# Four edits where attention hands over to the first expert: the end of a block, a token table, the order of one product, the place of a routing

**Trace summary.** How to read it: one execution, slowest core, us unless ns; L and a number is a source line. 1 busy time by engine, 2 the same in 40 slices (tenths; PEclk the granted TensorE clock), 3 DMA queues, 4 the chain that set the end, 5 groups by cost and what they waited for, 6 DMA issues and landing times.

```text
span 878.4 us, 17489 instructions
## 1 busy us (share of the span) xinstructions
PE 840.3 (96%) x6605; PEld 786.6 (90%) x6605; DVE 491.3 (56%) x1617; ACT 342.7 (39%) x815; POOL 299.7 (34%) x306
## 2 busy tenths in 40 slices
PE   6999999962899999999999999999999999999997
PEld 6999999962898998999899988998998999899986
DVE  6667676756765475565547443656475575642111
ACT  5666666631432432443243224332533433243222
POOL 1323233421423523532352335224423522442223
PEclk9999999985899999999999999999999999999999
DMA  6766566512503220430322030403220440421000
GB/s 153 170 149 159 149 156 153 138 28 66 147 9 96 66 83 1 124 109 13 104 74 68 1 97 28 122 12 113 73 59 1 124 120 1 123 74 49 1 1 36
DMA packets 117252, 71.42 MB, mean 81 GB/s; under 512 B 61616, under 2 KB 103600, under 8 KB 117168
## 3 DMA queue, kind: packets, MB, share of 16 engines
q1 hardware_dynamic: 114192, 60.85, 25.7%
q0 software_dynamic: 2976, 9.44, 3.4%
HBM read 60.83 MB, written 9.44 MB: 80 GB/s over the span
## 4 chain that ended last, share of the span: by engine, by line
PE 72%; DVE 4%; POOL 1%; DMA 1%; issue 1%; ACT 0%; SPq 0%; DVEq 0%; POOLq 0%; ACTq 0%
PE hp L1190 12%; PE hp L1191 11%; PE hp L1192 11%; PE acc L1260 8%; PE acc L1262 8%; PE acc L1261 8%; PE acc L1190 4%; PE acc L1192 3%; PE acc L1191 3%; PE rt L1144 2%; DVE wa_l L1552 1%; PE rt L1157 0%; DVE test L1414 0%; DVE test L1410 0%; DMA wa_raw<-in_moe_w_dram 0%
## 5 line engine op out<-in xcount | busy, mean ns | idle before, releaser
L1120 POOL TENSOR_TENSOR h_l<-h_raw,h_h 128x256 fp32r<-128x256 f32 (+1 forms) x128 | 115.3, 901 | 263.9 <-ACT h_h L1371 263.8
L1621 DVE TENSOR_TENSOR h_raw<-hp,gate 128x256 f32<-128x256 f32 (+1 forms) x128 | 58.5, 457 | 182.2 <-ACT gate L1363 181.3
L1190 PE MATMUL hp<-xy_h,res_h 128*128 128x256 f32 (+1 forms) x512 | 154.0, 301 | 0.0
L1191 PE MATMUL hp<-xy_l,res_h 128*128 128x256 f32 (+1 forms) x512 | 151.4, 296 | 0.0
L1192 PE MATMUL hp<-xy_h,res_l 128*128 128x256 f32 (+1 forms) x512 | 151.2, 295 | 0.0
L1108 POOL TENSOR_TENSOR wb_l<-wb_raw,wb_h 128x512 fp32r<-128x512 f32 x64 | 85.5, 1337 | 131.6 <-ACT wb_h L1311 131.6
L1363 ACT ACTIVATE gate<-hp 128x256 f32<-128x256 f32 (+1 forms) x128 | 52.6, 411 | 196.7 <-PE hp L1192 194.7
L1260 PE MATMUL acc<-res_h,h_h 128*128 128x512 f32 x288 | 116.7, 405 | 0.0
L1262 PE MATMUL acc<-res_h,h_l 128*128 128x512 f32 x288 | 113.5, 394 | 0.0
L1261 PE MATMUL acc<-res_l,h_h 128*128 128x512 f32 x288 | 113.5, 394 | 0.0
L1190 PEld LDWEIGHTS hp<-xy_h,res_h 128*128 128x128 f32 x512 | 96.5, 188 | 3.6
(11 more groups left out here) (217 smaller groups left out, 1725.9 us busy)
## 6 DMA issues: line engine op xcount, KB each, us to landing
wa_raw<-in_moe_w_dram SPq DMA_DIRECT2D x64, 256.0 KB, 3.4
wb_raw<-in_moe_w_dram SPq DMA_DIRECT2D x64, 256.0 KB, 3.2
q_rows<-in_q_dram SPq DMA_DIRECT2D x32, 128.0 KB, 3.6
k_rows<-in_k_dram SPq DMA_DIRECT2D x32, 128.0 KB, 3.0
v_rows<-in_v_dram SPq DMA_DIRECT2D x32, 128.0 KB, 2.4
stage<-in_moe_w_in_dram SPq DMA_DIRECT2D x8, 512.0 KB, 4.8
x_rows<-x_rows_sb SPq DMA_DIRECT2D x16, 256.0 KB, 4.1
stage<-in_moe_w_out_dram SPq DMA_DIRECT2D x8, 512.0 KB, 4.7
```

The source lines that it names most:

```text
L1120: pool.tensor_tensor(h_l[:, cols], h_raw[:, cols], h_h[:, cols].bitcast(FP32), ALU.subtract).then_inc(g_low, 1)
L1190: nc.tensor.matmul(out_, weights_h, cols_h, start=start, stop=False)
L1191: nc.tensor.matmul(out_, weights_h, cols_l, start=False, stop=False)
L1621: nc.vector.tensor_tensor(h_raw[:, h_cols(s, f)], hp[(A_NO[s, f] - 1) % 2][:, 0:width], gate[:, 0:width], ALU.mult).then_inc(g_done, 1)
```

**Starting point.**

| | before |
|---|---|
| time, median of 3 (lowest to highest) | 881.72 us (881.48 to 883.21) |
| profiled execution: time, span | 880.12 us, 878.4 us |
| TensorE matmul busy | 840.3 us, 96% of the span |
| TensorE busy in 180.00 to 192.50, 192.50 to 221.30 | 8.30 us, 8.94 us |
| TensorE busy in 221.30 to 224.40, 224.40 to 230.00 | 3.07 us, 5.60 us |
| TensorE busy in 230.00 to 240.00, 240.00 to 250.00, 250.00 to 262.00 | 9.62 us, 7.92 us, 12.00 us |
| granted clock in 192.50 to 224.40, from 224.40 on | 0.50, 1.00 |

**Computes.**

```python
x = attention(q, k, v)            # 4 batches x 8 heads x 576 x 64, causal window of 128, ALiBi bias
x = x.transpose(0, 2, 1, 3).reshape(2304, 512)
# capacity routing: 8 experts, 288 tokens each
logits = x @ w_gate
for idx in np.argsort(-logits.flatten()):
    tok, e = idx // 8, idx % 8
    if assigned[tok] < 0 and counts[e] < 288:
        assigned[tok] = e; counts[e] += 1
for e in range(8):
    mask = assigned == e
    out[mask] = np.maximum(x[mask] @ w1[e], 0) @ w2[e]      # 512 -> 1024 -> 512
h = out @ w_in                                             # 512 -> 2048
return (h * sigmoid(h)) @ w_out                            # 2048 -> 512
```

**Modification.** SyncE ends the attention block without waiting for the stores of x; GpSimd waits for them ahead of its first gather, and `rows` and two of three `out_rows` now lie in `x_rows`, which is kept. For the first expert `in_block` is made ahead of `onehot`, and ScalarE makes the second half of `token_parts`. The last piece of the first expert's rows is announced in two halves, and the first tile's product runs the four high by high products, then the four of the low weights, then the four of the low inputs. The first four hooks of the second routing move one slot back.

```diff
             store_x(NG - 1)
-            for pair in range(PAIRS):
-                sp.wait_ge(x_stored[pair], 2 * 16 * B)
...
-HOOK_LIST = {_j: [FIRST[2 * _j - 2] + _n for _n in ((9, 10, 12, 13) if _j == 1 else (8, 9, 12, 13))
+HOOK_LIST = {_j: [FIRST[2 * _j - 2] + _n for _n in ((10, 11, 13, 14) if _j == 1 else (8, 9, 12, 13))
                   + (16, 20, 24, 25, 28, 29, 32, 35, 39)] for _j in range(1, E)}
...
-        rows = sb("rows", [GT, GR, DM])
-        out_rows = sb("out_rows", [P, COLS // P, DM])
+        rows = keep["x_rows"][0:GT, 0:GR, :]
+        out_rows = [keep["x_rows"][:, GR, :], keep["x_rows"][:, GR + 1, :], sb("out_rows", [P, DM])[:]]
...
                 if j >= 1:
                     pool.wait_ge(xt_done, DC * j)
+                else:
+                    for stored in keep["x_stored"]:
+                        pool.wait_ge(stored, 2 * 16 * B)
...
+                    if j == 0:
+                        pe.wait_ge(parts_known, 1)
                     for t in range(NT):
                         last = nc.tensor.matmul(rt[:, 0:2 * BLOCKS], test[:, BLOCK * t:BLOCK * t + P],
                                                 token_parts[:, t, :], start=(t == 0), stop=(t == NT - 1))
...
+            def first_tile(out_, cols):
+                for n, (weights, inputs) in enumerate(((wa_h[0], xy_h), (wa_l[0], xy_h), (wa_h[0], xy_l))):
+                    for c in range(DC):
+                        if n == 0:
+                            pe.wait_ge(x_high, c + 1)
+                        elif n == 2:
+                            pe.wait_ge(x_low, c + 1)
+                        last = nc.tensor.matmul(out_, weights[:, P * c:P * (c + 1)], inputs[:, c, cols],
+                                                start=(n == 0 and c == 0), stop=(n == 2 and c == DC - 1))
+                last.then_inc(a_done, 1)
...
                 pe.wait_ge(wa_low, w + 1)
+                if w == 0:
+                    first_tile(hp[(no - 1) % 2][:, 0:CAP], cols)
+                    return
...
+                    if a == GR - 1 and c % 2 == 1:
+                        last.then_inc(xt_done, 2)
                 if a < GR - 1:
                     last.then_inc(piece_turned, 1)
-                else:
-                    last.then_inc(xt_done, DC)
...
+            act.wait_ge(blocks_known, 1)
+            act.wait_ge(init_seq, 3)
+            nc.scalar.activation(token_parts[:, :, BLOCKS:2 * BLOCKS], in_block, ACT.Copy, scale=part_no[:, 0:1]
+                                 ).then_inc(parts_known, 1)
             high_a(0)
             high_a(1)
...
-            act.wait_ge(xt_done, DC)
             for c in range(0, DC, 2):
+                act.wait_ge(xt_done, c + 2)
...
                     block_now = step(nc.vector.tensor_scalar(slot_block[:], slot[:], 5, None, ALU.arith_shift_right))
+                    need(block_now)
+                    if j == 0:
+                        nc.vector.tensor_tensor(
+                            in_block, slot_block[:, :, None].to_broadcast([P, NT, BLOCKS]),
+                            iota_row[:, None, 0:BLOCKS].to_broadcast([P, NT, BLOCKS]), ALU.is_equal
+                        ).then_inc(blocks_known, 1)
...
-                    nc.vector.tensor_scalar(token_parts[:, :, BLOCKS:2 * BLOCKS], in_block, part_no[:, 0:1], None,
-                                            ALU.mult).then_inc(dve_part, 1)
+                    if j == 0:
+                        last.then_inc(dve_part, 1)
+                    else:
+                        step(last)
+                        nc.vector.tensor_scalar(token_parts[:, :, BLOCKS:2 * BLOCKS], in_block, part_no[:, 0:1], None,
+                                                ALU.mult).then_inc(dve_part, 1)
```

More of the change, by code:

```diff
@@ L99, in gated_attention_moe @@
             "ident": sb("ident", [P, P]),
+            "x_rows": sb("x_rows_sb", [P, TB, DM]),
+            "x_stored": [ctx.enter_context(nc.semaphore(f"x_stored{i}")) for i in range(PAIRS)],
             "logits": sb("logits", [P, NT, E]),
@@ L125, in _ @@
         def _(sp):
+            for stored in keep["x_stored"]:
+                sp.wait_ge(stored, 2 * 16 * B)
             sp.dma_start(debug[0], x_dram).then_inc(s, 16)
@@ L208, in attention @@
     ident, logits, res_h, res_l = keep["ident"], keep["logits"], keep["res_h"], keep["res_l"]
+    x_rows, x_stored = keep["x_rows"], keep["x_stored"]
     with ExitStack() as ctx:
@@ L232, in attention @@
         rden = [sb(f"rden{i}", [P, 4]) for i in range(2)]
-        x_rows = sb("x_rows_sb", [P, TB, DM])
         xT = sb("xT", [P, TB * P])
@@ L271, in attention @@
         rank_seq = sem("rank_seq")
-        x_stored = [sem(f"x_stored{i}") for i in range(PAIRS)]
         staged = [sem(f"staged{i}") for i in range(2)]
@@ L994, in experts @@
         x_high, x_low = sem("x_high"), sem("x_low")
+        blocks_known, parts_known = sem("blocks_known"), sem("parts_known")
         piece_turned, piece_high = sem("piece_turned"), sem("piece_high")
@@ L1100, in store @@
                     pool.indirect_dma_start(
-                        out=out, in_=out_rows[:, t, :], in_offset=None,
+                        out=out, in_=out_rows[t], in_offset=None,
                         out_offset=bass.IndirectOffsetOnAxis(ap=out_tokens[:, n:n + 1], axis=0)
@@ L1332, in copy_out @@
                         act.wait_ge(scattered, 16 * TILES_OUT[k])
-                    nc.scalar.activation(out_rows[:, t, :], acc[t][:], ACT.Copy).then_inc(out_even, 1)
+                    nc.scalar.activation(out_rows[t], acc[t][:], ACT.Copy).then_inc(out_even, 1)
             act.wait_ge(ones_ready, 1)
             nc.scalar.activation(sig_warm[:], ones[:, 0:1], ACT.Sigmoid)
+            act.wait_ge(blocks_known, 1)
+            act.wait_ge(init_seq, 3)
+            nc.scalar.activation(token_parts[:, :, BLOCKS:2 * BLOCKS], in_block, ACT.Copy, scale=part_no[:, 0:1]
+                                 ).then_inc(parts_known, 1)
             high_a(0)
@@ L1496, in after @@
                     block_now = step(nc.vector.tensor_scalar(slot_block[:], slot[:], 5, None, ALU.arith_shift_right))
+                    need(block_now)
[5 more added lines that the diff above has]
+                    else:
+                        block_now = step(nc.vector.tensor_tensor(
+                            in_block, slot_block[:, :, None].to_broadcast([P, NT, BLOCKS]),
+                            iota_row[:, None, 0:BLOCKS].to_broadcast([P, NT, BLOCKS]), ALU.is_equal))
                     need(row_now)
@@ L1500, in after @@
                         iota_row[:, None, :].to_broadcast([P, NT, BLOCK]), ALU.is_equal))
[L1501 to L1504, removed]
+                    if j == 0:
+                        dve.wait_ge(blocks_known, 1)
+                    else:
+                        need(block_now)
                     need(new_now)
                     step(nc.vector.tensor_tensor(new[:], new[:], above[:], ALU.add))
-                    need(block_now)
-                    step(nc.vector.tensor_tensor(token_parts[:, :, 0:BLOCKS], in_block,
-                                                 tile_base[:, :, None].to_broadcast([P, NT, BLOCKS]), ALU.mult))
-                    nc.vector.tensor_scalar(token_parts[:, :, BLOCKS:2 * BLOCKS], in_block, part_no[:, 0:1], None,
-                                            ALU.mult).then_inc(dve_part, 1)
+                    last = nc.vector.tensor_tensor(token_parts[:, :, 0:BLOCKS], in_block,
+                                                   tile_base[:, :, None].to_broadcast([P, NT, BLOCKS]), ALU.mult)
+                    if j == 0:
+                        last.then_inc(dve_part, 1)
+                    else:
+                        step(last)
+                        nc.vector.tensor_scalar(token_parts[:, :, BLOCKS:2 * BLOCKS], in_block, part_no[:, 0:1], None,
+                                                ALU.mult).then_inc(dve_part, 1)
                 elif h == CLOSE[j] + 1:
@@ L1571, in copy_out @@
                         dve.wait_ge(scattered, 16 * TILES_OUT[k])
-                    nc.vector.tensor_copy(out_rows[:, t, :], acc[t][:]).then_inc(out_odd, 1)
+                    nc.vector.tensor_copy(out_rows[t], acc[t][:]).then_inc(out_odd, 1)
             reached_now = step(nc.vector.memset(reached[:], 0.0))
```

**After the run.** The edit hardly moved the run time (-0.19%).

| | before | after |
|---|---|---|
| time, median of 22 runs each (lowest to highest) | 882.15 us (879.64 to 883.27) | 880.38 us (879.57 to 881.11) |
| ratio after to before | | 0.9981, 95% interval 0.9975 to 0.9988 |
| profiled execution: time, span | 880.12 us, 878.4 us | 879.57 us, 877.8 us |
| SyncE's wait for the stored x | 3.2 us | none |
| GpSimd's first instruction of the second block | 192.49 | 191.74 |

The change made the kernel 1.8 us faster, 0.19%. The runs of the kernel before spread over 3.6 us, twice what the change is worth, and those of the changed kernel over 1.5 us, so one pair of profiles doesn't explain the medians.

The account below looks back on a forecast made before the run. The prediction took TensorE, 96% busy, to bound the kernel, with losses mostly where attention hands over to the first expert. Terms 0.75 + 0.15 + 0.85 + 0.6 = 2.35 us gave 879.4 us, range 878.0 to 881.3.

Parts of the forecast that it names:

- The moved hooks: Second routing: a6 runs in TensorE's 2.2 us gap, 1.1 us sooner; 0.5 us comes back at slot 16; 0.6 us net.
- SyncE's wait at the end of the attention: Attention's end: without the wait for stored x, VectorE is last and the next block begins sooner; saves 0.75 us.
- The half table on ScalarE: First expert's token table: half moves from VectorE to idle ScalarE, and earlier `in_block` pays some 0.1 us; 0.15 us net.
- The first product from the high halves: First expert's first tile: starts just behind TensorE's counts, near 220.45 instead of 221.33, not behind the low half; 0.85 us.
- the granted clock should rise as much earlier as dense work begins earlier: TensorE's clock, 0.50 until 224.40, rises earlier by as much as dense work does; nothing added for it.
- a way to the other side: Clock rises no earlier, first tile gains half; fourth test late at slot 16 holds dense layers over 3 us: 883.5 us.

**Why the time fell by 1.8 us and not by 2.35.**

The main cause of the gain, as far as the runs show it, is one that the forecast didn't have: the changed kernel is mostly free of a fall of TensorE's clock that most executions of the kernel before have. In the kernel before, TensorE stood idle for 2.2 us near 240 us, and in three of four traces with that idle stretch its granted clock fell to 0.50 (1.2 GHz) 0.3 to 0.6 us after it, for some 3.4 us of dense products: the way from the first second-layer tile to the first dense tile then took 26.9 us instead of 25.4. The moved hooks shorten the stretch to 1.65 us (the clock fell in two of five traces). With the moved hooks alone the fall cost only some 0.7 us more (26.25 against the 25.6 of the changed kernel), for TensorE would have waited for the thresholds in part of that time. The other trace with the fall, 26.4, is of the kernel with one weight split later, which has no such wait, so it doesn't give this price.

Filling the idle stretch of the kernel before with products that nobody reads, without any edit of the change, gave 880.22 us, ratio 0.9978 (0.9966 to 0.9989). The products let no later work start sooner, and yet the kernel gained 2 us: so idleness there costs the kernel before something near the change's whole gain. That it does so through the clock shows in the mean granted clock of the timed runs. In the traces only executions without the fall reach 0.980. With the idle products 6 of 8 runs of the kernel before do, without them 1 of 66, and of the changed kernel 16 of 22. And with such products in both kernels, the one before and the changed one, the times are the same, 880.22 us (ratios of 0.9978 and 0.9982, with intervals some 2 us wide).

How the gain divides is only estimated: weighting the traces' distances, (25.4 + 3/4 of 1.5) against (25.6 + 2/5 of 0.7), gives the moved hooks 0.7 us. The change without them measured 0.9992 (0.9983 to 1.0), they alone 0.9992 (0.9982 to 1.0002), so about 0.7 us for each part, neither clear of nothing by much. The moved hooks don't keep the clock up by themselves either: with them alone none of 11 runs lies at 0.980 or more, with the other three edits alone 1 of 12, with all four 16 of 22. These runs come from different chips, and why both parts are needed stays open.

That the total came out near the forecast is in part luck: the 0.75 us for SyncE's wait are mostly absent, the early start won half, and the clock near 240, which stood in no term, made up for part of them.

The Trainium skill, "TensorE: Matmul & The Clock Gate", section "What's actually happening", says that the monitor behind the clock runs free of the kernel, so that the point where the clock changes varies between executions. The traces agree: the same kernel had its rise 3.1, 4.8 and 4.5 us behind the first product, and its fall in two profiles of three. The page puts the variation at 0.5 us to either side; measured from the first product it was 1.7 us from one end to the other.

Point by point:

- **SyncE's wait at the end of the attention, forecast at 0.75 us: wrong, though the first two profiles differ by just this (192.49 and 191.74).** It was read from the one execution in which the stores took 3.2 us and the block started 1.31 us behind VectorE. In the five other traces that keep the wait it lasted 1.3 to 1.5 us, and the stores landed in time (the block started 0.66 to 0.67 us behind VectorE, the same as without the wait), and the changed kernel with the wait put back took 879.99 us, ratio 0.9978, not longer than the changed kernel. The new wait ahead of the gather was free, as said.
- **The half table on ScalarE, forecast at 0.15 us: right.** The start of the counts over the table moved by 0.92 us, 0.17 more than the block's start.
- **The first product from the high halves, forecast at 0.85 us: near at its start, half of it at its end.** It moved by 1.63 us in all where 0.75 + 0.15 + 0.85 = 1.75 was forecast, and 0.92 of that was there at the counts, so 0.71 was its own. Over more executions: five traces with this edit and the half table have the first product 27.97 us behind the block's start on average, five with neither 28.83: 0.86 us for the two, where 1.0 was forecast. But at the first second-layer tile the means are 35.10 and 35.52: 0.42 us. With the old order of products alone put back, the changed kernel measured 0.9987 (0.9978 to 0.9995) against 0.9981, not told apart.
- **The step "the granted clock should rise as much earlier as dense work begins earlier": wrong, and it mis-sized the two terms above.** The rise came on average 33.0 us behind the block's start without the early product and 33.1 with it (31.9 to 33.6 and 32.6 to 33.7), and in all eleven traces the clock had been at 0.50 for 34.1 us when it rose, whatever had been changed. So the time won was spent at half speed. The forecast had this as a way to the other side: that half came about, and its other half, a late test that holds the dense layers by over 3 us, did not.
- **The moved hooks, forecast at 0.6 us: the size is near, the reasons are not.** The tile that now runs in the idle stretch came sooner by 1.15 us more than what lay before it (2.05 against 0.90 at VectorE's first threshold test), where 1.1 was forecast. Given back were 1.35 us (2.05 less the 0.70 left at the first dense tile) and not 0.5, and at slot 13 instead of slot 16: the second threshold test began 0.19 us behind a subtraction on GpSimd and took 3.04 us instead of 2.11. With that subtraction moved one slot on, the test took 2.11 us and TensorE's wait was gone. Where the clock didn't fall, the moved hooks even cost 0.1 to 0.2 us (25.6 against 25.4 from the first second-layer tile to the first dense tile). By the traces, what they are worth they owe to the clock.

The estimate from the traces, 0.42 for the early product and table, 0.7 for the hooks and 0.65 for the SyncE wait in one execution of six, some 0.1, sums to 1.2 us. The measured interval is 1.1 to 2.2 us (0.9988 and 0.9975 of 882.15). What lies above the 1.2 is not explained; the share of executions in which the clock falls is known from few traces, and the granted clocks of the runs bound it only loosely.

**What to carry to other kernels.**

Before pricing a wait from a profile, ask whether it is there in every execution: where the timed runs of one kernel spread by 3 us, one profile is one draw, and a second and third profile of the kernel before are the cheapest experiment. An idle stretch of TensorE can cost more than its length, if the clock falls behind it; a few products without use in it show at once whether it does. What is started earlier while the clock is still low won only half here of the time by which it was early, as the clock's rise did not move with it.

**What the runs showed of the hardware.**

- An idle stretch of 2.2 us between dense stretches of TensorE was followed by a fall of the granted clock to 0.50 in three traces of four, one of 1.65 to 1.7 us in two of five, and where it was cut to 0.75 or 0.5 us in none of two. The fall came 0.3 to 1.3 us after work had begun again, 17.1 us behind the last rise in all five, and lasted some 3.4 us, though TensorE was busy throughout (3.30 us busy in a window of 3.30).
- VectorE's threshold test of 128x1820 elements took 2.11 us with nothing beside it, and 3.02 to 3.04 us where a subtraction on GpSimd had begun 0.2 us ahead of it. Where the test had begun first it kept its 2.12 us, and the subtraction took 2.8 to 2.9 us instead of 1.3. So in each case the one that began second was lengthened. The changed kernel has both:

```profile
234.45 2.12 DVE L1441 SCALAR_TENSOR_TENSOR test<-rungs,base,key_hi 128x1820 bf16<-128x1820 f32 x1
234.80 2.92 POOL L1114 TENSOR_TENSOR wb_l<-wb_raw,wb_h 128x512 fp32r<-128x512 f32 x1 [1.67 <-ACT wb_h L1334]
...
243.02 1.32 POOL L1114 TENSOR_TENSOR wb_l<-wb_raw,wb_h 128x512 fp32r<-128x512 f32 x1 [4.08 <-ACT wb_h L1334]
243.21 3.04 DVE L1441 SCALAR_TENSOR_TENSOR test<-rungs,base,key_hi 128x1820 bf16<-128x1820 f32 x1
```

The Trainium skill, "GPSIMD Engine Reference", section "Key points", says that GpSimd shares its SBUF interfaces with VectorE, and that the two contend where VectorE has two SBUF inputs or runs in a mode with two ports. The trace agrees: the test has two, and with the subtraction moved away it took 2.11 us.
- Operations of 20 elements on VectorE took 1.2 to 1.3 us instead of 0.17 in the setup of the second routing, where two such subtractions ran from 234.80 to 238.94.
